# A fused attention and mixture-of-experts kernel: a third output buffer, the guard of the sums added with the outputs, and constant rows staged

### What is the reference?

```python
def _attn_ref(q, k, v):
    scores = scale * np.matmul(q, k.transpose(0, 1, 3, 2))
    mask = block_i >= block_j                       # blocks of 64 positions
    scores = np.where(mask, scores, -1000000000.0)
    scores = scores - np.max(scores, axis=-1, keepdims=True)
    attn = np.exp(scores)
    attn = attn / (np.sum(attn, axis=-1, keepdims=True) + 1e-09)
    return np.matmul(attn, v).astype(np.float32)

def reference(**kwargs):
    attn_out = _attn_ref(**attn_kwargs)
    x = np.ascontiguousarray(attn_out.transpose(0, 2, 1, 3)).reshape(B * S, H * D)
    x = _moe_ref(x=x, **moe_kwargs)
    return _moe2_ref(x=x, **moe2_kwargs)
```

### What does the change do?

- The buffers of taken outputs become three (`SLOTS`). The waits of `take_out` look three pairs back.
- 1e-9 is added to the sums as `take_out` moves them: ScalarE by `activation` with a bias column that is 0 on output rows and 1e-9 on sum rows, VectorE by `tensor_scalar` with such a column. `invert` is then a reciprocal alone.
- GpSimd's `rest_q` and `rest_k` are two instructions each, one for each head; their semaphores count twice.
- The mask rows and ones come whole from the host (`rows_q` 4 rows, `rows_k` 13 rows), are loaded into a part of `xT` that is not yet written, zeroed ahead, and copied from there over all 64 upper partitions of the operand buffers: those of buffer 0 by VectorE ahead of its `cast_q(0)`, those of buffers 1 and 2 by ScalarE. GpSimd's six memsets of these rows are gone, as is the small `own_rows` load.
- The memsets of `v_high` and `v_low` move from VectorE to GpSimd.
- ScalarE copies `k_again[0]` first, then makes `k_parts[0]`, then sets constant rows; before it set mask rows first. SyncE issues `load_v(0)` ahead of `load_q(1)`.

```diff
+SLOTS = 3
+        guard = sb("guard", [P, 2])
+        tmp[1] = [sb(f"tmp_a{h}", [P, S])[:] for h in range(2)]
...
+        flat = xT[:].rearrange("p c n -> p (c n)")
+        staged = (flat[D:2 * D, 0:2 * S], flat[D:2 * D, 2 * S:2 * S + 2 * PADDED])
+        def load_rows(engine):
+            engine.wait_ge(stage_zeroed, 2)
+            at_own = MAX_ROW - D
+            engine.dma_start(staged[0][0:MASKS], rows_q.rearrange("m h k -> m (h k)")).then_inc(rows_loaded[0], 16)
+            for at, own in ((0, rows_k[0:MASKS]), (at_own, rows_k[MASKS:MASKS + MAX_ROWS])):
+                rows = staged[1][at:at + own.shape[0]]
+                engine.dma_start(rows, own.rearrange("m h k -> m (h k)")).then_inc(rows_loaded[1], 16)
+        def rows_of(u, side):
+            return (q_top, k_again)[side][u][D:2 * D].rearrange("p h k -> p (h k)")
...
             load_q(0)
-            for side in range(2):
-                sp.dma_start(mask_raw[D:D + MASKS, side], masks[side].rearrange("m i k -> m (i k)")).then_inc(masks_loaded, 16)
+            load_rows(sp)
             sp.dma_start(ident[:], identity).then_inc(ident_loaded, 16)
             load_k(1, sp)
+            load_v(0)
             load_q(1)
-            sp.dma_start(own_raw[MAX_ROW:MAX_ROW + MAX_ROWS], own_rows).then_inc(masks_loaded, 16)
-            load_v(0)
...
 # GpSimd
+            nc.gpsimd.memset(staged[1], 0.0).then_inc(stage_zeroed, 1)
             nc.gpsimd.memset(v_raw[D:2 * D, FULL], 0.0).then_inc(pads_zeroed, 1)
             for u in range(OPERANDS):
-                nc.gpsimd.memset(q_top[u][D:2 * D].bitcast(F32), 0.0).then_inc(rows_zeroed, 1)
-                nc.gpsimd.memset(k_again[u][D:2 * D].bitcast(F32), 0.0).then_inc(rows_zeroed, 1)
...
+            for u in range(2):
+                nc.gpsimd.memset(v_high[u][:].bitcast(F32), 1.0).then_inc(v_set, 1)
+                nc.gpsimd.memset(v_low[u][:].bitcast(F32), 0.0).then_inc(v_set, 1)
...
-                nc.gpsimd.tensor_tensor(q_mix[u][0:D], q_raw[n % 2][0:D], q_top[u][0:D].bitcast(F32), ALU.subtract).then_inc(q_rested, 1)
+                for h in range(2):
+                    nc.gpsimd.tensor_tensor(q_mix[u][0:D, h], q_raw[n % 2][0:D, h], q_top[u][0:D, h].bitcast(F32), ALU.subtract).then_inc(q_rested, 1)
...
 # VectorE
-                if n >= 2:
-                    dve.wait_ge(normalized, 3 * (n - 1))
-                nc.vector.tensor_copy(tmp[n % 2][1], whole_out[1]).then_inc(out_taken[1], 1)
+                if n >= SLOTS:
+                    dve.wait_ge(normalized, 3 * (n - SLOTS + 1))
+                nc.vector.tensor_scalar(tmp[n % SLOTS][1], whole_out[1], guard[:, 1:2], None, ALU.add).then_inc(out_taken[1], 1)
             def invert(n):
                 dve.wait_ge(sums_in[n % 2], 32 * (n // 2 + 1))
-                nc.vector.tensor_scalar(den[:], sums[:, n % 2], 1e-9, None, ALU.add).then_inc(den_ready, 1)
-                dve.wait_ge(den_ready, n + 1)
-                nc.vector.reciprocal(inverses[:, n % 2], den[:]).then_inc(inv_ready, 1)
+                nc.vector.reciprocal(inverses[:, n % 2], sums[:, n % 2]).then_inc(inv_ready, 1)
...
+            nc.vector.memset(staged[0], 0.0).then_inc(stage_zeroed, 1)
+            for side in range(2):
+                dve.wait_ge(rows_loaded[side], 16 * (side + 1))
+                nc.vector.tensor_copy(rows_of(0, side), staged[side]).then_inc(first_rows, 1)
...
 # ScalarE
-                if n >= 2:
-                    act.wait_ge(normalized, 3 * (n - 1))
-                nc.scalar.copy(tmp[n % 2][0], whole_out[0]).then_inc(out_taken[0], 1)
+                if n >= SLOTS:
+                    act.wait_ge(normalized, 3 * (n - SLOTS + 1))
+                nc.scalar.activation(tmp[n % SLOTS][0], whole_out[0], ACT.Identity, bias=guard[:, 0:1]).then_inc(out_taken[0], 1)
+            def set_rows(u):
+                for side in range(2):
+                    act.wait_ge(rows_loaded[side], 16 * (side + 1))
+                    nc.scalar.copy(rows_of(u, side), staged[side]).then_inc(rows_ready, 1)
...
             load_k(0, act)
-            mask(0)
-            cast_k(0)
-            nc.scalar.copy(k_again[0][0:D, :, 0:S], k_raw[0][0:D]).then_inc(first_k_again, 1)
-            own(0)
+            act.wait_ge(k_loaded[0], 32)
+            nc.scalar.copy(k_again[0][0:D, :, 0:S], k_raw[0][0:D]).then_inc(first_k_again, 1)
+            cast_k(0)
+            set_rows(1)
...
 # TensorE, scores(n, "one")
-                    if n < OPERANDS:
-                        pe.wait_ge(masks_ready, 5 * n + 4)
+                    if n == 0:
+                        pe.wait_ge(first_rows, 2)
+                    elif n < OPERANDS:
+                        pe.wait_ge(rows_ready, 2 * n)
```

More of the change, by code:

```diff
@@ L15, with attention @@
 KEPT_AT, KEPT = 86016, 12288
-def attention(nc, qT, kT, v, identity, masks, own_rows, xT, prefetch, prefetched, kept, done):
+SLOTS = 3
+def attention(nc, qT, kT, v, identity, rows_q, rows_k, xT, prefetch, prefetched, kept, done):
     PAIRS, D, _, S = qT.shape
@@ L26, in attention @@
     SCALE = D ** -0.5
-    MASKS = masks.shape[1]
     MAX_ROW = 96
-    MAX_ROWS = own_rows.shape[0]
+    MAX_ROWS = 2 * FULL + 1
     LATER = S - P
@@ L78, in attention @@
         neg_max = sb("neg_max", [P, TILES, MAX_ROW + MAX_ROWS])
-        mask_raw = sb("mask_raw", [P, 2, FULL * BLOCK])
-        own_raw = sb("own_raw", [P, 2])
-        den = sb("den", [P, S // D])
+        guard = sb("guard", [P, 2])
+        tmp[1] = [sb(f"tmp_a{h}", [P, S])[:] for h in range(2)]
         work = ctx.enter_context(nc.psum_tensor("work", [P, 5, 512], F32))
@@ L88, in attention @@
         ident_loaded = sem("ident_loaded")
-        masks_loaded = sem("masks_loaded")
-        rows_zeroed = sem("rows_zeroed")
+        stage_zeroed = sem("stage_zeroed")
+        rows_loaded = [sem(f"rows_loaded{side}") for side in range(2)]
+        first_rows = sem("first_rows")
+        rows_ready = sem("rows_ready")
         pads_zeroed = sem("pads_zeroed")
+        guard_set = sem("guard_set")
         v_set = sem("v_set")
-        masks_ready = sem("masks_ready")
         q_loaded = [sem(f"q_loaded{u}") for u in range(2)]
@@ L114, in attention @@
         values_done = sem("values_done")
-        den_ready = sem("den_ready")
         block = ctx.enter_context(nc.Block())
@@ L129, in unit_of @@
             return a[:, int(unit[-1]), at:at + WIDE[unit[:-1]]]
-        def masked(a, h, side):
-            return a[D:D + MASKS, h, 0:FULL * P].rearrange("p (i b k) -> p i b k", b=2, k=BLOCK)[:, :, side]
+        MASKS = rows_q.shape[0]
+        flat = xT[:].rearrange("p c n -> p (c n)")
[9 more added lines that the diff above has]
+            return (q_top, k_again)[side][u][D:2 * D].rearrange("p h k -> p (h k)")
         def load_k(n, engine):
@@ L143, in load_q @@
                 if n >= 2:
-                    sp.wait_ge(q_rested, n - 1)
+                    sp.wait_ge(q_rested, 2 * (n - 1))
                 sp.dma_start(q_raw[n % 2][0:D], qT[n]).then_inc(q_loaded[n % 2], 16)
             def load_next_k(n):
-                sp.wait_ge(k_rested, n - 1)
+                sp.wait_ge(k_rested, 2 * (n - 1))
                 if n == 2:
@@ L215, in _ @@
         def _(pool):
+            nc.gpsimd.memset(staged[1], 0.0).then_inc(stage_zeroed, 1)
             nc.gpsimd.memset(v_raw[D:2 * D, FULL], 0.0).then_inc(pads_zeroed, 1)
             for u in range(OPERANDS):
-                nc.gpsimd.memset(q_top[u][D:2 * D].bitcast(F32), 0.0).then_inc(rows_zeroed, 1)
-                nc.gpsimd.memset(k_again[u][D:2 * D].bitcast(F32), 0.0).then_inc(rows_zeroed, 1)
-            for u in range(OPERANDS):
                 nc.gpsimd.memset(k_again[u][0:D, :, S:PADDED].bitcast(F32), 0.0).then_inc(pads_zeroed, 1)
-            pool.wait_ge(rows_zeroed, 2 * OPERANDS)
+            nc.gpsimd.memset(guard[0:D, 0:1], 0.0).then_inc(guard_set, 1)
+            nc.gpsimd.memset(guard[D:2 * D, 0:1], 1e-9).then_inc(guard_set, 1)
+            nc.gpsimd.memset(guard[0:D, 1:2], 1e-9).then_inc(guard_set, 1)
+            nc.gpsimd.memset(guard[D:2 * D, 1:2], 0.0).then_inc(guard_set, 1)
             pool.wait_ge(pads_zeroed, 1 + OPERANDS)
+            pool.wait_ge(guard_set, 4)
+            for u in range(2):
+                nc.gpsimd.memset(v_high[u][:].bitcast(F32), 1.0).then_inc(v_set, 1)
+                nc.gpsimd.memset(v_low[u][:].bitcast(F32), 0.0).then_inc(v_set, 1)
+            pool.wait_ge(v_set, 4)
+            for u in range(2):
+                nc.gpsimd.memset(v_high[u][D:2 * D, FULL].bitcast(F32), 0.0).then_inc(v_set, 1)
+            pool.wait_ge(v_set, 6)
             nc.gpsimd.memset(neg_max[:], 0.0).then_inc(pads_zeroed, 1)
@@ L238, in rest_k @@
                 pool.wait_ge(k_cast, n + 1)
-                nc.gpsimd.tensor_tensor(k_parts[u][D:2 * D, :, 0:S], k_raw[n % 2][D:2 * D], k_parts[u][D:2 * D, :, 0:S].bitcast(F32),
-                                        ALU.subtract).then_inc(k_rested, 1)
```

(73 more changed lines are left out.)

### Where does the old version spend its time?

How to read it: one execution, slowest core, us unless ns; L and a number is a source line. 1 busy time by engine, 2 the same in 40 slices (tenths; PEclk the granted TensorE clock), 3 DMA queues, 4 the chain that set the end, 5 groups by cost and what they waited for, 6 DMA issues and landing times.

```text
span 1085.8 us, 16647 instructions
## 1 busy us (share of the span) xinstructions
PE 1026.2 (95%) x5904; PEld 944.2 (87%) x5905; DVE 450.5 (41%) x951; ACT 367.1 (34%) x690; POOL 536.1 (49%) x391
## 2 busy tenths in 40 slices
PE   2989889989899999999999999999999999999996
PEld 2989889877798989898989888989898989899895
DVE  4768777866422424242424573222222222222221
ACT  4958777874321313131313431212121111111110
POOL 7567786842000020202020235997878787878742
PEclk9979998999999999999999999999999999999998
DMA  6566986418495010101030226362636353544303
GB/s 140 147 142 158 225 204 148 121 46 259 129 367 229 2 58 0 58 0 58 0 136 1 88 101 231 78 192 62 184 68 184 68 175 76 173 79 136 39 2 48
DMA packets 73586, 125.18 MB, mean 115 GB/s; under 512 B 12986, under 2 KB 30530, under 8 KB 73538
## 3 DMA queue, kind: packets, MB, share of 16 engines
q1 hardware_dynamic: 64418, 103.36, 32.6%
q0 software_dynamic: 8960, 20.61, 9.5%
q10 hardware_dynamic: 160, 0.59, 0.2%
HBM read 78.65 MB, written 36.67 MB: 106 GB/s over the span
## 4 chain that ended last, share of the span: by engine, by line
PE 68%; DVE 2%; POOL 1%; issue 1%; ACT 0%; POOLq 0%; DVEq 0%
PE ps_turn L1571 11%; PE ps_b L1547 10%; PE ps_x L1547 10%; PE ps_x L1642 9%; PE ps_b L1624 8%; PE ps_a L1624 8%; PE ps_small L1571 8%; PE ps_a L1527 1%; PE ps_small L1519 1%; PE ps_turn L1509 1%; POOL w_high L1102 1%; POOL w_low L1108 1%; DVE ab_low L1375 0%; POOL out L1150 0%; PE ps_small L1501 0%
## 5 line engine op out<-in xcount | busy, mean ns | idle before, releaser
L1093 POOL DMA_INDIRECT expert_rows<-x_rows,slot_idx x36 | 41.7, 1158 | 309.7 <-DVE slot_idx L1447 300.5
L1150 POOL DMA_INDIRECT out<-y_tile,out_rows x40 | 63.3, 1581 | 76.8 <-DVE y_tile L1311 72.4
L1180 ACT CAST xT_high<-ps_a 128x512 fp32r<-128x512 f32 x40 | 23.3, 587 | 196.9 <-PE ps_a L1527 196.9
L1547 PE MATMUL ps_b<-xT_high,w_high 128*128 128x256 f32 (+3 forms) x256 | 78.6, 307 | 2.1 <-DVE xT_low L1295 1.4
L273 DVE TENSOR_TENSOR pT_low<-work,pT_high 128x512 fp32r<-128x512 f32 (+2 forms) x112 | 67.9, 628 | 27.3 <-ACT work L353 26.8
L1454 DVE TENSOR_TENSOR prod<-ps_b,prod 128x384 f32<-128x384 f32 x48 | 26.8, 558 | 125.9 <-ACT prod L1248 125.9
L1248 ACT COPY prod<-ps_a 128x384 f32<-128x384 f32 x48 | 23.1, 481 | 164.1 <-PE ps_b L1624 164.1
L1547 PE MATMUL ps_b<-xT_low,w_high 128*128 128x256 f32 (+3 forms) x256 | 77.9, 304 | 0.0
L1547 PE MATMUL ps_b<-xT_high,w_low 128*128 128x256 f32 (+3 forms) x256 | 77.8, 304 | 0.0
L1547 PE MATMUL ps_x<-xT_high,w_high 128*128 128x256 f32 (+3 forms) x256 | 77.3, 302 | 0.0
L1547 PE MATMUL ps_x<-xT_low,w_high 128*128 128x256 f32 (+3 forms) x256 | 77.2, 302 | 0.0
(11 more groups left out here) (255 smaller groups left out, 3044.0 us busy)
## 6 DMA issues: line engine op xcount, KB each, us to landing
spare<-e_w SPq DMA_DIRECT2D x16, 1024.0 KB, 5.4
w_raw<-e_w SPq DMA_DIRECT2D x16, 1024.0 KB, 8.1
expert_rows<-zeros SPq DMA_DIRECT2D x8, 1290.0 KB, 14.6
ex_rows<-expert_rows SPq DMA_DIRECT2D x40, 258.0 KB, 4.1
k_raw<-kT SPq DMA_DIRECT2D x30, 288.0 KB, 4.8
out<-zeros SPq DMA_DIRECT2D x11, 512.0 KB, 10.5
q_raw<-qT SPq DMA_DIRECT2D x16, 288.0 KB, 4.7
q_mix<-q_top SPq DMA_DIRECT2D x16, 288.0 KB, 3.2
```

The lines of the kernel that those rows point to most:

```text
L1093: nc.gpsimd.indirect_dma_start(out=rows_dram, out_offset=bass.IndirectOffsetOnAxis(ap=slot_idx[:, k, t:t + 1], axis=0), in_=x_rows[:, t, : ...
L1150: nc.gpsimd.indirect_dma_start(out=out, out_offset=bass.IndirectOffsetOnAxis(ap=out_rows[:, j:j + 1], axis=0), in_=y_tile[j][:], in_offset ...
L1180: nc.scalar.copy(xT_high[:, :, j * P:(j + 1) * P], ps_xT[j % XS][:].rearrange("p (c t) -> p c t", t=P)).then_inc(xhigh, 1)
L1547: mm = nc.tensor.matmul(ps_hT[q % HS][:, 0:rows.stop - rows.start], lhsT[:, c, f * P:(f + 1) * P], rhs[:, c, rows], start=(n == 0), stop=( ...
```

### How fast was the old version?

| what | value |
|---|---|
| time, median of 3 runs | 1094.45 us (1086.84 to 1098.66) |
| the profiled execution | 1087.63 us, its span 1085.8 us, granted clock 0.982 |
| TensorE matmul (PE) busy | 1026.2 us, 95% |
| VectorE (DVE) busy | 450.5 us, 41% |
| ScalarE (ACT) busy | 367.1 us, 34% |
| GpSimd (POOL) busy | 536.1 us, 49% |

### What happened to the run time?

The edit saved 2.9% of the run time.

The changed kernel takes 1063.46 us (median of 4 runs, 1059.72 to 1064.29), beside 1096.33 us for the kernel before with its further run on that chip (4 runs, 1086.84 to 1098.66): ratio 0.9709, 95% interval 0.9646 to 0.9773. It is faster; the medians lie 32.9 us apart. The profiled executions are closer than the medians: 1087.63 us before, 1064.29 us after, spans 1085.8 and 1062.5 us, 23.3 us apart.

The account below looks back on a forecast made before the run. TensorE, busy 95% of the span, was taken to bound the kernel. Gains of 12 + 6 + 4.5 + 0.5 = 23 us, and a little more for the median, made 1094.45 - 26, about 1068 us, between 1056 and 1082.

Parts of the forecast that it names:

- Idle time: Steady part of attention: a third buffer ends ScalarE's wait for GpSimd, and about 12 of TensorE's 14.8 us of waits go.
- Clock: TensorE's clock after stalls at 66 to 70 and in 160 to 170 us: about 6 and 3 us lost, 6 of 9 regained.
- Start: Opening: with k first and rows copied by VectorE, TensorE's first matmul comes near 11 us instead of 15.65 us, gaining 4.5 us.
- Guard and halves: 1e-9 added at take-over and GpSimd's subtractions split by head: fractions of a microsecond off or between engines with slack, 0.5 us.
- The median: Whole kernel: the median run, slower than the profiled one, should hold more stalls, so it gains 3 us beyond the 23 us.
- The way to end slower: Late constant rows and TensorE waiting for GpSimd's rests, half a microsecond in 16 pairs, 5 us at start, clock falling: 1101 us.

### Why was the prediction right, and where a term of it was not?

The prediction forecast 1068 us with a range of 1056 to 1082 us; measured were 1063.46 us. Its gain was 12 us of TensorE's idle time, 6 us of clock, 4.5 us of earlier start, 0.5 us of small things, and 3 us more because the median run was slower than the profiled one.

**The main cause is the third buffer.** Put alone into the kernel before, it took the median from 1088.95 to 1064.9 us, 24.05 us; taken alone out of the changed kernel it cost 23.8 us (1058.26 to 1082.03 us). That is some four fifths of the gain on that chip. The chain was as forecast: the inverses of the sums came back late by DMA, so GpSimd normalized late, so the output buffer came free late, so ScalarE's move of the next outputs into it (the take-over) waited 16.5 us in nine pieces with all exponentials of the next pair behind it, and TensorE waited 14.8 us for the rests that rounding these exponentials leaves. With the third buffer ScalarE's wait for GpSimd is gone altogether, though GpSimd itself still waits 19.0 us for the inverses. That wait no longer holds up ScalarE.

**Idle time, said 12 us: right.** TensorE's idle time from 40 to 200 us fell from 14.8 to 3.6 us, 11.2 us. What remains is mostly a new wait, as forecast in kind: at 133.68 us the scores of the next pair started after 2.30 us of idle time, as the DMA that copies k for them landed. It was issued at 126.23 us, landings there took 7.4 us, and the DMA engines were full (share 0.84 to 1.06 from 120 to 135 us) with a load of 1 MB of later weights issued at 121.15 us. In four profiled executions with the new start and three buffers such waits add up to 3.5, 2.0, 1.7 and 2.7 us; with TensorE kept busy through the opening they are 0.5 us. With the third buffer alone they are 0.5 us too, and the copy was issued 1.3 us earlier, at 124.89 us. That the load of weights is to blame was not tried.

**Clock, said 6 of 9 us: the mechanism was right, the size too small.** The granted clock over 40 to 200 us was 0.94 before and is 1.00 after. Two stretches at half clock, 13.65 and 6.83 us, are gone: 10.2 us. The prediction priced the two at 9 us and counted 6 of them, without a reason for the other 3. In the profiled execution no wait that remained before the end of attention, up to 2.30 us, was followed by half clock. In three others with the new start 3.4 us at half clock stood beside such a wait (at 130 us after 1.75 us, at 122 us after 1.71 us, at 129 us after 2.67 us). The Trainium skill, "TensorE: Matmul & The Clock Gate", section "HAM oscillation", describes such a fall of the clock behind waits; the trace of the kernel before agrees, with TensorE idle 2.7 us ahead of the first stretch at 0.50.

**Start, said 4.5 us: won at the first matmul, not carried unchanged to the end.** The first matmul came 4.29 us earlier, at 11.36 us, by the steps that the prediction named, two or three copies of about 1 us each behind a landing at 8 us: VectorE began at 8.07 us with the first of two copies of rows and one of q, 0.75 to 0.82 us each. The first pair's maxima kept their length, as forecast: from the first matmul to their transposes it is 7.40 us before and 7.42 us after. The step that failed comes behind them, where the sum takes it that all later work moves with the first. From the first pair's transposes to the second's it is 13.70 us before and 16.40 us after, since matmuls ran at half rate until 37.4 us (before: until 33.6 us). In the profiled execution 0.46 us were left at the third pair; in another execution of the same kernel, with the fast rate from 31.2 us on, 3.4 us were left. Holding TensorE busy with matmuls of zeros through the opening brought the fast rate ahead of the first pair's maxima and made the kernel 5.66 us faster (1061.07 to 1055.41 us, guard and halves left out in both). What the start is worth in the median stays open: start, guard and halves together were worth 6.6 us with three buffers and 6.9 us with two, more than the 5 us said for them, and no run had the start alone. The Trainium skill, same page, section "Part 1: The HAM clock gate", says that the slow clock is the idle default, that activity releases it, and that the length of the slow opening varies from run to run. The traces agree on all three: one shape of matmul took 0.57 us and then 0.37 us, and the change came at 8.9 us where TensorE was kept busy, at 31.2 and at 37.4 us in two executions of the changed kernel. The section puts the cost of the opening under 1% of a typical span; here holding the fast rate through it was worth 0.5%.

**Guard and halves, said 0.5 us: open.** These are the 1e-9 added as the outputs are taken over, and GpSimd's subtractions split by head. Without them, and with start and buffer kept, the kernel took 0.9732 of the time before, with them 0.9719 and 0.9709 on two occasions, all within each other's intervals. What shows in the traces goes both ways. ScalarE's take-over grew from 0.64 to 0.74 us and a pair without waits from 11.23 to 11.27 us; VectorE's addition of 1e-9, which had taken up to 1.44 us, is gone.

**The median, said 3 us beyond the profiled gain: too little.** The profiled executions differ by 23.3 us, as the sum of 23 us has it, but that they agree so well is partly luck: two of its terms were off in opposite directions (start about 4 us less, clock 4 us more). The medians differ by 32.9 us with the further run of before (1096.33 us), 9.6 us more than the profiled executions, and by 30.7 us on another chip. The profiled execution of before was one of its fastest, 8.7 us under that median; the changed kernel's was 0.8 us over its own, the slowest of its four. Clock lost behind the stalls differs between executions: 20.5 us at half clock between 40 and 200 us in that of before, and in an execution of the change with two buffers a clock of 0.89 over the same 160 us. That this is also why the other executions of before were slower is likely, but they have no trace.

**The way to end slower, put at 1101 us, did not come.** Its costs were rows that land late and TensorE waiting for GpSimd's rests, half a microsecond in each of 16 pairs and 5 us at the start. They add up to 13 us and would give 1107 us, not 1101 us. In the trace the rows were there at 8.07 and 9.70 us, and TensorE's waits show none for GpSimd.

### What carries over to other kernels?

When an engine waits for a buffer whose release hangs on a slow round trip, count the distance in iterations before tuning the trip: one more buffer removed the whole wait for it here, though the trip was no faster (the inverses' last DMA landed in 4.1 us in the median, before in 3.9 us), and with 11.2 us of idle time went 10.2 us lost to half clock. Price an earlier start by what the first full iterations gain, not by the first instruction: a start that leaves TensorE with gaps may in part only lengthen its slow stretch, and 46 matmuls of zeros ahead of and between the first ones were worth 5.66 us, where 4.29 us of earlier start had left 0.46 us at the third pair in one execution and 3.4 us in another. Read medians and profiled executions apart when the kernel before has stalls, since the execution that was profiled can lie well under the median, here by 8.7 us.

### What did the runs show of the hardware?

- TensorE at full clock fell to half within an opening with gaps: with matmuls of zeros until about 11 us the clock was 1.00 from 12 to 15 us, TensorE was busy 1.65 and 1.73 us in two stretches of 3 us, and from 16.8 to 30.5 us the clock stood at 0.50. With 18 more such matmuls in the gaps it did not fall before 206 us.
- The slow opening's end differed by 6.2 us between two executions of one kernel (37.4 and 31.2 us), with matmuls no more than 0.1 us apart until 31 us.
- VectorE's addition of 1e-9 to 128x9 numbers took 0.16 us in seven of fourteen cases and 0.74 to 1.44 us in the others. In all of these other seven it ended 0.03 to 0.05 us after the end of a GpSimd instruction that ran when it began, so it seems to have waited for that one. Two lines from the kernel before:

```profile
50.24 2.65 POOL L234 TENSOR_TENSOR q_mix<-q_raw,q_top 64x1152 fp32r<-64x1152 f32 x1 [3.20 <-DVE q_top L315]
...
51.51 1.43 DVE L307 TENSOR_SCALAR den<-kept 128x9 f32<-128x9 f32 x1
```

GpSimd ends at 52.89 us, VectorE at 52.94 us. In none of the seven short cases had a GpSimd instruction more than 0.1 us to run when the addition began. No run here was made to separate this.
